# The second, sparse layer rebuilt: routing by token tile, bf16 ranks, a slot table summed in PSUM, rows gathered per tile

**Profiler page.** How to read it: one execution, slowest core, us unless ns; L and a number is a source line. 1 busy time by engine, 2 the same in 40 slices (tenths; PEclk the granted TensorE clock), 3 DMA queues, 4 the chain that set the end, 5 groups by cost and what they waited for, 6 DMA issues and landing times.

```text
span 1647.3 us, 21247 instructions
## 1 busy us (share of the span) xinstructions
PE 1569.6 (95%) x7516; PEld 1309.9 (80%) x7517; DVE 609.7 (37%) x1021; ACT 469.7 (29%) x864; POOL 324.4 (20%) x527
## 2 busy tenths in 40 slices
PE   7999999999999999999999999999999992799998
PEld 6899998788888888888888888888888771577776
DVE  5888888342221211211211322322222234554324
ACT  4777777112111111111111211211111132654113
POOL 4445444100300300210020030030030004332202
PEclk8999999999999999999999999999999995899999
DMA  4665664100100110110110110020020014754310
GB/s 121 177 156 141 157 141 162 52 1 0 69 35 1 62 40 0 51 51 0 51 51 0 51 51 0 0 102 0 0 82 21 0 52 141 262 191 143 132 45 24
DMA packets 50405, 115.94 MB, mean 70 GB/s; under 512 B 7862, under 2 KB 9910, under 8 KB 50368
## 3 DMA queue, kind: packets, MB, share of 16 engines
q1 hardware_dynamic: 44432, 102.39, 20.1%
q10 hardware_dynamic: 3536, 6.75, 1.5%
q0 software_dynamic: 2400, 6.31, 1.0%
HBM read 81.58 MB, written 13.40 MB: 58 GB/s over the span
## 4 chain that ended last, share of the span: by engine, by line
PE 85%; DVE 4%; DMA 3%; issue 3%; POOL 3%; ACT 1%; SPq 1%; DVEq 0%; ACTq 0%; POOLq 0%
PE psum L391 24%; PE psum L393 24%; PE psum L392 24%; PE psum L624 3%; DMA w_raw<-in_moe_w_dram 2%; PE psum L613 2%; PE psum L637 1%; PE psum L638 1%; PE psum L614 1%; PE psum L595 1%; PE psum L829 1%; DVE row_min L1118 1%; PE psum L649 1%; POOL x_sorted L530 1%; DVE pt_lo L1108 1%
## 5 line engine op out<-in xcount | busy, mean ns | idle before, releaser
L976 ACT ACTIVATE h_hi<-psum 128x512 fp32r<-128x512 f32 x192 | 114.9, 599 | 867.5 <-PE psum L393 867.5
L391 PE MATMUL psum<-xt_lo,w_hi 128*128 128x512 f32 x768 | 303.9, 396 | 0.2 <-DVE xt_lo L1213 0.2
L393 PE MATMUL psum<-xt_hi,w_lo 128*128 128x512 f32 x768 | 301.1, 392 | 0.0
L391 PE MATMUL psum<-w_lo,h_hi 128*128 128x512 f32 x768 | 300.0, 391 | 0.0
L393 PE MATMUL psum<-w_hi,h_lo 128*128 128x512 f32 x768 | 299.3, 390 | 0.0
L392 PE MATMUL psum<-w_hi,h_hi 128*128 128x512 f32 x768 | 298.9, 389 | 0.0
L392 PE MATMUL psum<-xt_hi,w_hi 128*128 128x512 f32 x768 | 298.8, 389 | 0.0
L1298 DVE SCALAR_TENSOR_TENSOR h_lo<-psum,h_hi 128x512 fp32r<-128x512 f32 x192 | 132.7, 691 | 360.8 <-ACT h_hi L976 360.7
L424 POOL CAST w_hi<-w_raw 128x512 fp32r<-128x512 f32 x64 | 39.9, 624 | 813.1 <-PE psum L393 803.8
L1341 DVE SCALAR_TENSOR_TENSOR tok<-psum,route,tok 128x512 f32<-128x512 f32 x84 | 57.5, 744 | 384.6 <-PE psum L393 384.6
L393 PEld LDWEIGHTS psum<-xt_hi,w_lo 128*128 128x128 f32 x768 | 144.2, 188 | 33.4
(11 more groups left out here) (236 smaller groups left out, 1903.5 us busy)
## 6 DMA issues: line engine op xcount, KB each, us to landing
w_raw<-in_moe_w_dram SPq DMA_DIRECT2D x32, 2048.0 KB, 8.3
k_hh<-k_hi SPq DMA_DIRECT2D x32, 192.0 KB, 3.0
x_sorted<-zeros SPq DMA_DIRECT2D x21, 257.0 KB, 3.9
x_row<-x_sorted ACTq DMA_DIRECT2D x19, 256.0 KB
k_raw<-in_k_dram SPq DMA_DIRECT2D x8, 384.0 KB, 3.2
v_raw<-in_v_dram SPq DMA_DIRECT2D x16, 192.0 KB, 3.5
k_b<-k_lo SPq DMA_DIRECT2D x16, 192.0 KB, 3.3
q_raw<-in_q_dram SPq DMA_DIRECT2D x7, 384.0 KB, 3.7
```

Source lines behind the costliest of these rows:

```text
L391: pe.matmul(acc, a[0], b[1], start=start, stop=False)
L393: return pe.matmul(acc, a[1], b[0], start=False, stop=stop)
L976: act.activation(h_s[0][:, f, :], psum[:, f % 4, :], ACT.Relu).then_inc(m1.h_hi, 1)
```

**Old kernel.**

| what | value |
| --- | --- |
| time, median of 3 | 1654.47 us |
| the profiled execution: its own time, its span | 1649.05 us, 1647.3 us |
| TensorE matmul busy (PE) | 1569.6 us, 95% of the span |
| VectorE, ScalarE, GpSimd busy | 609.7, 469.7, 324.4 us |
| mean granted clock of TensorE | 0.978 |
| 1340 to 1350 us: TensorE busy | 10.00 us |
| 1350 to 1360 us | 8.14 us |
| 1360 to 1370 us | 1.58 us |
| 1370 to 1380 us, 1380 to 1390 us | 0.00, 0.00 us |
| 1390 to 1400 us, 1410 to 1420 us | 6.86, 9.98 us |
| 1420 to 1440 us | 15.39 us of 20 |
| 1440 to 1460 us | 16.53 us of 20, clock 0.83 |
| 1460 to 1647 us | 175.4 us of 187.3 |

**Task.**

```python
def reference(...):                       # N, D, E, F = 1536, 512, 8, 1024
    x = attention(q, k, v, proj)          # 2 x 8 heads, 768 rows, head size 64, masked by hash bucket
    x = _moe_ref(x, w_gate, w1, w2)       # dense: every expert for every row, weighted by P
    return _moe2_ref(x, expert_emb, tau, w1, w2)

def _moe2_ref(x, expert_emb, tau, w1, w2):
    xn = x / (norm(x) + 1e-6)
    en = expert_emb / (norm(expert_emb) + 1e-6)
    logits = xn @ en.T / tau
    expert_idx = np.argmax(logits, axis=1)
    probs = softmax(logits)
    gate_w = probs[np.arange(N), expert_idx]
    for e in range(E):
        mask = expert_idx == e
        h = np.maximum(x[mask] @ w1[e], 0.0)
        out[mask] = gate_w[mask, None] * (h @ w2[e])
```

**Change tried.** The routing is done one tile of 128 tokens at a time. TensorE turns the tile, multiplies it in fp32 with the embeddings, adds up each token's rank among the tokens of its expert by two bf16 matmuls (in the tile, and a running count of the tiles ahead), and multiplies a one-hot of the lane by a one-hot of expert and block into a table of token numbers, which is summed over several tiles in PSUM. These steps for tiles 0 to 10 stand between the matmuls of the last dense expert. The rows are stored in their own order to DRAM, and there is no scatter and no clearing of a sorted list; GpSimd gathers the 128 rows of each tile, and the weights of its tokens, by indirect DMA. `first_idx`, the rows of the first tile, is taken from the table ahead of the rest. The raw weights of sparse expert 1 get places of their own, and the raw `w2` has two buffers from then on. GpSimd splits no weights until the first gathers are issued. Transposes of the identity (`keep_busy`) stand in some of TensorE's waits.

```diff
-            fill(it - 1)
...
+        def store_x(t):
+            sp.wait_ge(m1.y, (E - 1) * TT + t + 2)
+            sp.dma_start(x_rows_v[t // IT, :, t % IT, :], tok[:, t, :]).then_inc(s_x_stored, 16)
+        for t in range(2 * CT):
+            store_x(t)
+        sp.wait_ge(m1.up, CH * KF * E + 1)
+        sp.wait_ge(m2.w1_in, 16)
+        sp.dma_start(w1_odd_raw[:], m2.wa[1]).then_inc(m2.w1_in, 16)
+        for t in range(2 * CT, TT - 1):
+            store_x(t)
         sp.wait_ge(m2.w1_lo, 1)
-        sp.dma_start(w1_raw[:], m2.wa[1]).then_inc(m2.w1_in, 16)
-        sp.wait_ge(s_sorted, 16 * TT)
-        sp.dma_start(meta[:, 1:, :], x_sorted[0:SLOTS * P, DM:ROW].rearrange("(i p) c -> p i c", p=P)).then_inc(s_meta, 16)
-        sp.wait_ge(m2.w2_lo, HF)
-        sp.wait_ge(s_w2_pool, KF - HF)
-        sp.wait_ge(s_xrow, 16)
-        sp.dma_start(w2_raw[:], m2.wb[1]).then_inc(m2.w2_in, 16)
-        with sp.Fori(2, E) as e:
+        sp.wait_ge(m2.w1_in, 32)
+        sp.dma_start(w1_raw[:], m2.wa[2]).then_inc(m2.w1_in, 16)
+        store_x(TT - 1)
+        sp.wait_ge(s_x_stored, 16 * TT)
+        sp.wait_ge(s_squares, 2 * CT)
+        sp.wait_ge(m2.w2_in, 16)
+        sp.dma_start(w2_odd_raw[:], m2.wb[1]).then_inc(m2.w2_in, 16)
+        sp.wait_ge(m2.w2_in, 32)
+        sp.dma_start(w2_raw_of[0][:], m2.wb[2]).then_inc(m2.w2_in, 16)
+        sp.wait_ge(s_p_ready, 1)
+        sp.dma_start(weights_v, per_tok[:, 2, :].rearrange("p (b t) -> p b t", b=B)).then_inc(s_p_stored, 16)
+        for e in range(3, E):
+            done = 1 if e == 3 else e - 1
+            sp.wait_ge(m2.w2_lo, KF * done)
+            sp.wait_ge(s_w2_dve, 4 * done)
+            sp.wait_ge(m2.w2_in, 16 * e)
+            sp.dma_start(w2_raw_of[e % 2][:], m2.wb[e]).then_inc(m2.w2_in, 16)
             sp.wait_ge(m2.w1_lo, e)
+            sp.wait_ge(m2.w1_in, 16 * e)
             sp.dma_start(w1_raw[:], m2.wa[e]).then_inc(m2.w1_in, 16)
-            sp.wait_ge(m2.w2_lo, HF * e)
...
-        for t in range(TT):
-            pool.indirect_dma_start(x_sorted, bass.IndirectOffsetOnAxis(ap=pos[:, t:t + 1], axis=0),
-                                    tok[:, t, :], None).then_inc(s_sorted, 16)
...
+        def gather(dst, src, idx, done):
+            pool.indirect_dma_start(dst, None, src, bass.IndirectOffsetOnAxis(ap=idx, axis=0)).then_inc(done, 16)
         def store(i):
             pool.wait_ge(s_y2, i + 1)
-            copy(idx_now[:], out_idx[:, bass.ds(i, 1)]).then_inc(s_idx, 1)
+            pool.wait_ge(s_xrow, 16 * i + 32)
+            copy(idx_now[:], tab[:, bass.ds(i, 1), :].rearrange("p i c -> p (i c)")).then_inc(s_idx, 1)
             pool.wait_ge(s_idx, i + 1)
             pool.sem_inc(s_pool_go, 1)
-            pool.indirect_dma_start(out, bass.IndirectOffsetOnAxis(ap=idx_now[:], axis=0), y_row[:], None,
+            pool.indirect_dma_start(out, bass.IndirectOffsetOnAxis(ap=idx_now[:, 0:1], axis=0), y_row[:], None,
                                     bounds_check=N - 1, oob_is_err=False).then_inc(s_out2, 16)
-            pool.wait_ge(s_out2, 16 * i + 16)
-            pool.sem_inc(s_y_free, 1)
         def store_tiles(e):
             first, end = tile_range(pool, e)
             with pool.Fori(first, end) as i:
                 store(i)
-        w2_lo2(0, 0)
-        w2_lo2(1, 1)
-        pool.wait_ge(s_meta_ready, 1)
-        with pool.Fori(0, E // 2 - 1) as e2:
+                gather(p_now[:], weights, idx_now[:, 1:2], s_p)
+                pool.wait_ge(s_xrow_t, i + 2)
+                pool.sem_inc(s_pool_go, 1)
+                gather(x_row[:], x_rows, idx_now[:, 2:3], s_xrow)
+                pool.wait_ge(s_out2, 16 * i + 16)
+                pool.wait_ge(s_p, 16 * i + 16)
+                pool.sem_inc(s_y_free, 1)
+        pool.wait_ge(s_x_stored, 16 * TT)
+        pool.wait_ge(s_first_idx, 1)
+        gather(x_row[:], x_rows, first_idx[:], s_xrow)
+        pool.wait_ge(m2.routed, 1)
+        pool.wait_ge(s_xrow_t, 1)
+        gather(x_row[:], x_rows, tab[:, 1, 1:2], s_xrow)
+        pool.wait_ge(s_p_ready, 1)
+        w2_lo2(0, 0, w2_raw, [(6, 4), (7, 4)])
+        first_w1_lo(range(2, KD))
+        pool.wait_ge(s_p_stored, 16)
...
+        def turn_token(t, bank):
+            pe.wait_ge(m1.y, (E - 1) * TT + t + 2)
+            if t > 0:
+                pe.wait_ge(s_squares, t)
+            for kd in range(KD):
+                tr = pe.transpose(psum[:, bank, kd * P:kd * P + P], tok[:, t, kd * P:kd * P + P], ident[:])
+            tr.then_inc(s_turned, 1)
+        def token_logits(t, bank):
+            pe.wait_ge(s_copied, t + 1)
+            for kd in range(KD):
+                mm = pe.matmul(psum[:, bank, 0:E], x_t[:, kd, :], emb_t[:, kd, :], start=(kd == 0), stop=(kd == KD - 1))
+            mm.then_inc(s_logits, 1)
+        def token_rank(t, bank):
+            pe.wait_ge(s_chosen, t + 1)
+            pe.matmul(psum[:, bank, 0:E], prior[:], chosen[:], start=True, stop=False)
+            pe.matmul(psum[:, bank, 0:E], ones_b[:], counts[:, t % 2, :], start=False, stop=True).then_inc(s_rank, 1)
+        def table_part(t, bank):
+            pe.wait_ge(s_cell, t + 1)
+            pe.matmul(psum[0:CELLS, bank, 0:P], cell[:].rearrange("p e r -> p (e r)"), lane_id[:], start=t in FIRST_PART,
+                      stop=t in LAST_PART).then_inc(s_table, 1)
+        def keep_busy(n):
+            for i in range(n):
+                pe.transpose(psum[:, 7, 0:P], ident[:], ident[:])
+        def tokens_beside(j, n):
...
+        def tokens_between(f, i, n):
+            t = 2 * CT - 1 + i
+            if f == 2:
+                turn_token(t, 0)
+            if f == (3 if i == 0 else 1):
+                if i == 0:
+                    pe.wait_ge(m1.h_lo, KF * n + 7 + 5)
+                table_part(t - 1, 3)
+            if f == 4:
+                token_logits(t, 1)
+            if f == 7:
+                token_rank(t, 2)
...
+                    if last and c == 2 and f > 0:
+                        if f == 1:
                             pe.wait_ge(m1.y, CT * n + 1)
-                        turn_x(m2, c - 1, f - 2, 4 + f - 2)
+                        if f in (4, 6):
+                            table_part(f // 2 + 2, 7)
+                        if f in (3, 5, 7):
+                            token_rank(f // 2 + 3, 6)
+                        if f in (2, 4, 6):
+                            token_logits(f // 2 + 3, 5)
...
+        table_part(TT - 2, 3)
+        turn_token(TT - 1, 0)
+        keep_busy(4)
+        token_logits(TT - 1, 1)
+        keep_busy(8)
+        token_rank(TT - 1, 2)
+        pe.wait_ge(s_total_in, 1)
+        pe.matmul(psum[0:E, 5, 0:1], counts[:, TT % 2, :], ones_b[:, 0:1], start=True, stop=True).then_inc(s_total, 1)
+        keep_busy(10)
+        table_part(TT - 1, 3)
+        pe.wait_ge(s_added, 3)
+        pe.matmul(psum[:, 4, 0:1], table[0:CELLS, :], ident[0:CELLS, 0:1], start=True, stop=True).then_inc(s_first, 1)
+        pe.wait_ge(s_begin_in, 1)
+        pe.matmul(psum[0:CELLS, 6, 32:33], earlier[0:E, :], spot[0:E, 5:6], start=True, stop=True)
+        pe.matmul(psum[0:1, 6, 48:48 + E + 1], spot[0:E, 4:5], reach[0:E, :], start=True, stop=True).then_inc(s_begin, 1)
+        pe.wait_ge(s_slot_in, 1)
+        pe.matmul(psum[:, 7, 0:COLS], table[0:CELLS, :], slot_of[0:CELLS, :], start=True, stop=True).then_inc(s_slots, 1)
         pe.wait_ge(m2.routed, 1)
+        keep_busy(12)
+        pe.wait_ge(s_first_lo, 1)
         def turn_row(i):
...
+        def token(t, bank):
+            if t > 0:
+                act.wait_ge(s_logits, t)
+            act.wait_ge(s_turned, t + 1)
+            act.copy(x_t[:].rearrange("p k i -> p (k i)"), psum[:, bank, :]).then_inc(s_copied, 1)
+            act.wait_ge(s_copied, t + 1)
+            act.activation(psum[:, bank, :], tok[:, t, :], ACT.Square,
+                           accum_out=per_tok[:, 0, t:t + 1]).then_inc(s_squares, 1)
...
+        def choose(t, bank):
+            dve.wait_ge(s_logits, t + 1)
+            scores_, best = psum[:, bank, 0:E], per_tok[:, 4, t:t + 1]
+            link(dve.tensor_reduce(best, scores_, AX.X, ALU.max))
+            link(dve.scalar_tensor_tensor(pick[:], scores_, best, per_exp[:, 3, :], ALU.is_ge, ALU.mult))
+            link(dve.tensor_reduce(spot[:, 0:1], pick[:], AX.X, ALU.max))
+            link(dve.tensor_scalar(chosen[:], pick[:], spot[:, 0:1], None, ALU.is_equal))
+            dve.sem_inc(s_chosen, 1)
+            link(dve.tensor_tensor(counts[:, (t + 1) % 2, :], counts[:, t % 2, :], chosen[:], ALU.add))
+            if t == TT - 1:
+                dve.sem_inc(s_total_in, 1)
+            link(dve.tensor_copy(logit[:, t, :], scores_))
+        def find_cell(t, bank):
+            dve.wait_ge(s_rank, t + 1)
+            link(dve.tensor_tensor(pick[:], psum[:, bank, 0:E], chosen[:], ALU.mult))
+            link(dve.tensor_reduce(spot[:, 1:2], pick[:], AX.X, ALU.add))
```

(185 more changed lines are left out.)

297 lines of the change are left out of this document (146 added, 151 removed).

**Predicted.** TensorE was taken to bound the kernel except between the two layers. The terms -25 + 9 - 12 summed to -28 us, giving 1626 us, range 1608 to 1645, faster with 0.93.

**Outcome.** New time over old: 0.995, so faster.

| kernel | median | runs | ratio to before, 95% interval |
| --- | --- | --- | --- |
| before | 1654.47 us | 9 | |
| changed | 1645.16 us | 9 | 0.995 [0.9939, 0.9962] |

The change took 9.3 us off, 0.5%. The profiled execution after the change has a time of 1645.81 us and a span of 1644.0 us. The first trace of the kernel before (span 1647.3 us) was a short one: a second trace of it spans 1651.2 us, and 3.1 of the 3.9 us between these two lie in the sparse layer.

What follows compares the result with a forecast made beforehand.

Steps and rivals of the forecast that it cites:

- The turn between the layers: Between dense and sparse layer: last tile's routing, one gather, turn and split take 16 us for 41 us; 25 us go.
- Earlier weights and a better clock behind the turn: After the restart: earlier expert 1 loads and second w2 buffer save 8 us idle, shorter gap 4 us slow clock.
- Routing woven into the dense matmuls: Eleven tiles' routing between dense matmuls: 5 us extra TensorE work and 4 us waits for VectorE, 9 us back.
- The rival: Woven tiles are chains of nearly 5 us; TensorE mostly stands still twelve times, 48 us for 9, about 1665 us.

**Why the prediction was wrong.**

The forecast was 1626 us (1608 to 1645), 28 us less than before; measured were 1645.16 us, 9.3 us less. Its direction was right, its size three times too large. **The main cause: two losses that the change brought along. VectorE's splits of weights, put ahead of the sums of token tiles in the last dense chunk, cost 10 us (with them behind the sums the kernel takes 1635.06 us), and new addresses of the arrays cost 9 us, by slower matmuls in the dense layer (with the large arrays back at the places of before it takes 1636.53 us).** With both undone the changed kernel takes 1624.12 us against 1654 us before. That this is near the forecast's 1626 us is luck in part: its trace, beside the second one of the kernel before, has +14.1 us in the last dense expert where +9 were forecast, and -16.6 us in the sparse matmuls where -12 were.

- **The turn between the layers, forecast -25 us: right in mechanism, slightly too large.** The scatters, their issue and the routing of all tokens at once were said to give way to one tile's routing and one gather. From the last dense to the first sparse matmul it went from 42.7 to 20.5 us, -22.3 us. The routing of the last tile took 9.2 us where 8.5 were counted, and gather, turn and split 7.6 us from the gather's issue, as counted. The rest is mostly the last tile's sum, which begins 2.1 us after the end of the matmuls, because the routing of the tile before and a split of 1.2 us stand ahead of it (with the splits behind the sums, the turn takes 17.6 us), and 0.9 us ahead of the gather's issue.
- **Earlier weights and a better clock behind the turn, forecast -12 us: about right.** The sparse matmuls went from 245.5 us (248.6 in a second trace) to 230.0 us. TensorE's idle time in them fell from 17.5 to 11.9 us, 6 us where 8 were forecast, and the waits for `g_row`, the result of the sparse first product, from 17.4 to 6.3 us. Its busy time for the same 1020 records fell from 228.4 to 218.5 us with the mean granted clock up from 0.95 to 0.98, 10 us where 4 were forecast. How much belongs to expert 1's own buffers and how much to the second `w2` buffer was not tried.
- **Routing woven into the dense matmuls, forecast +9 us: this step failed.** It counted 5 us of extra TensorE work and 4 us of waits; the last dense expert grew by 25.0 us from its second chunk on. 10.2 us of that, and more at the turn, are the order of VectorE's queue in the last chunk: the prediction looked at how long each routing step takes, and not at what stands ahead of it in the same queue. TensorE needs the sum of a tile 1.4 us into the next tile's matmuls; VectorE came to it only after the routing of the tile before and 1.2 to 2.4 us of splits. Of four waits of 6.7 us in all, three, 5.0 us, lie in the last chunk's second product, and they were not the whole cost: at two of them, of 2.06 us each, the granted clock fell to 0.50, for 6.8 and for 3.4 us, and 10.2 us at half the clock lose about 5.1 us, the other half of the 10.2 us. With the splits moved, the only wait for a sum left took 0.5 us, behind the product; the clock stayed at 1.00 in the product, which went from 40.4 to 30.2 us. The remaining 14.8 us hold 1.1 us of waits for the one-hots of a cell and 1.0 us of slower matmul groups (16 of 0.065 us, below); the other 12.7 us are the woven work less that of before, where 5 were counted. So the term for TensorE's work was too small by more than half as well. The fp32 products of one tile with the embeddings alone hold TensorE for 0.95 to 1.00 us.
- **Nothing was forecast for the dense layer's first 22 chunks, and they grew by 10.1 us.** The forecast put this term at nothing without a reason. Their matmuls are the same. The change shortened `tok` by two columns and so moved the turned rows by 96 bytes; twelve matmuls of the first product take 2.81 us in place of 2.745 us, 192 times. That the addresses do this, and not some other part of the change, was shown from both sides: the kernel before with the turned rows moved by 32 bytes, and what lies behind them by 64, loses 8.5 us (1662.92 us), and the changed kernel with the large arrays back at the old places has 2.745 us again and takes 1636.53 us. The price is one against the places of before, which are not the best ones: with the weights at another place the changed kernel took 1627.15 us, its splits still ahead of the sums.
- **The rival, 1665 us through twelve full stops of TensorE, did not happen.** While the seven tiles ahead of the last product were routed, TensorE was idle for 0.2 us; the four beside it, where a tile's sum is needed at once, brought 6.3 us of idle time.

**What stays open** is the rule of the placement. Start of the arrays in a partition, modulo 256 bytes (xt, and the split weights with `h`, which share a residue), and the group of twelve. The starts are worked out from the sizes in the kernels; only their differences are certain, since no run shows where the first array begins:

| kernel | xt | weights, h | group | median |
| --- | --- | --- | --- | --- |
| before | 224 | 160 | 2.745 us | 1654.47 us |
| before, xt moved 32 bytes | 0 | 224 | 2.798 us | 1662.92 us |
| changed | 128 | 224 | 2.810 us | 1645.16 us |
| changed, xt moved 32 bytes | 160 | 32 | 2.798 us | 1643.67 us |
| changed, weights moved 32 bytes | 128 | 0 | 2.798 us | 1643.94 us |
| changed, both as before | 224 | 160 | 2.745 us | 1636.53 us |
| changed, xt as before, weights not | 224 | 224 | 2.718 us | 1627.15 us |

Every fast case has xt at 224, so xt matters, but the last two rows differ in the weights' and `h`'s place alone, and by 9 us, of which some 6 are the pace in the dense layer and the rest mostly the clock behind it. In the kernel of the second row, padding behind xt moved the weights by 64 bytes as well; which of the two moves cost its 8.5 us is not separated. The place within 64 bytes is not the criterion: the kernel before and the changed one with xt moved 32 bytes agree in it for both (224 and 160, 160 and 32), and differ by 0.053 us a group.

**What to carry to other kernels.**

When steps of one engine are woven between another's, look at what the in-order queue does right ahead of each result that is waited for; work with slack, such as a split for a later layer, goes behind it. A wait of two microseconds in a dense stream of matmuls can cost several more through the clock. And when arrays change size, compare the pace of the matmuls that were not touched: shifts of 32 to 256 bytes moved this kernel by 0.5 to 1.1%, either way, so a change is judged fairly only with the large operands at the same places.

**What the runs showed of the hardware.**

- The pace of back-to-back fp32r matmuls of 128x128 by 128x512 depends on where their operands lie in SBUF: 2.718 to 2.810 us for twelve, 3.4%, at the same clock of 1.00 and with no wait. The Trainium skill, page SBUF — State Buffer, section Operand start alignment, says which starts are legal and adds that its runs timed nothing; these runs do show a cost, without a rule.
- In the changed kernel the granted clock fell from 1.00 to 0.50 behind a wait of TensorE of 2.06 us after more than a millisecond of nearly unbroken work, and rose about 7 us later while matmuls ran without a gap. A wait of 0.92 us was followed by no fall, a second one of 2.06 us by 3.4 us at 0.50. Such a wait does not always bring a fall: with the large arrays at the places of before, the same wait of 2.06 us ended at 1344.2 us, and the clock stayed at 1.00 until 1363.6 us, when a second wait of 2.06 us had just ended. The Trainium skill, page TensorE: Matmul & The Clock Gate, section What's actually happening, says that the throttled state is the default and that activity releases it; the rise to 1.00 at 1363.0 us in the changed kernel, while matmuls ran, agrees. Windows of the changed kernel with the arrays moved back (stretch: us, busy PE, PEld, DVE, ACT, POOL (instructions), clock, DMA share, GB/s):

```profile
1340.00:1346.00 6.00, 3.73 (x18) 2.51 (x18) 3.93 (x7) 0.98 (x2) 0.00 (x0) 1.00 0.13 44
1346.00:1363.00 17.00, 13.60 (x71) 9.93 (x70) 9.74 (x29) 5.41 (x9) 0.00 (x0) 1.00 0.04 16
```

- Transposes of the identity put into the waits of the turn did not keep the clock at 1.00: it is 0.50 from 1388 to 1392 us while TensorE is busy all the time with them and the last tile's products, 1.00 from 1394 to 1397 us, and 0.50 again when the first sparse matmuls start. No run leaves them out, so what they do to the clock is not shown. In the windows of the changed kernel (same columns):

```profile
1388.00:1392.00 4.00, 4.00 (x20) 3.72 (x19) 0.88 (x5) 3.65 (x8) 0.00 (x0) 0.50 0.53 161
...
1394.00:1397.00 3.00, 1.50 (x12) 1.00 (x10) 1.49 (x9) 0.21 (x1) 0.39 (x1) 1.00 0.91 328
...
1402.00:1407.00 5.00, 3.52 (x11) 2.55 (x10) 3.77 (x9) 4.15 (x8) 0.94 (x1) 0.50 0.93 349
```
